# Attention with two MoE layers on one core: the last keys turned by a full-array matmul, one layout for g, row numbers copied earlier

### What does this kernel compute?

```python
def _attn_ref(q, k, v, cap):
    scores = np.matmul(q, k.transpose(0, 1, 3, 2)) / np.sqrt(q.shape[-1])
    scores = cap * np.tanh(scores / cap)
    scores = scores - np.max(scores, axis=-1, keepdims=True)
    attn = np.exp(scores)
    attn = attn / (np.sum(attn, axis=-1, keepdims=True) + 1e-09)
    return np.matmul(attn, v)

def _moe_ref(x, w_in, w_out):
    r = np.maximum(x @ w_in, 0.0)
    return (r * r) @ w_out

def _moe2_ref(x, w_gate, w1, w2):
    logits = x @ w_gate
    # walk all (token, expert) pairs from the largest logit down; a pair is taken
    # if the token is free and the expert has fewer than N / E tokens
    ...
    for e in range(E):
        mask = assigned == e
        out[mask] = np.maximum(x[mask] @ w1[e], 0.0) @ w2[e]
    return out

def reference(...):
    x = _attn_ref(...)        # as rows of 768
    return _moe2_ref(_moe_ref(x, w_in, w_out), w_gate, w1, w2)
```

### Which lines change?

Four things are changed.

- In `turn_qk` the fourth block of k holds 64 columns of output. It was a transpose of 64 rows against the 64x64 identity; it is now an ordinary f32 matmul of all 128 rows against the first 64 columns of the 128x128 identity (the other 64 rows meet zeros of the identity).
- g of two neighbouring units lies as [part, k, 448 tokens], where it was three chunks of 128 tokens and a rest of 64, each with parts and k of its own. With it `g_hi` and `g_lo` are one instruction for each step instead of two, and `gate` has one matmul of 224 columns where it had one of 192 and one of 32.
- The order of the 14 tiles of `down`, the rows of each store and the row scales follow: most tiles are now 128 successive rows of a pair, stored in two runs where half of them had four. The first weight load of expert 0 waits for four tiles instead of three.
- In `gather_rows` the copy of the first row numbers stands ahead of the wait for the last stores.

```diff
-        TILES = [(p, i) for p in (0, 1) for i in range(3)] + [(0, 3), (1, 3)] + [(p, i) for p in (2, 3) for i in range(3)]
+        TILES = [(0, 0), (0, 1), (0, 2), (0, 3), (1, 0), (1, 1), (1, 2), (2, 0), (2, 1), (2, 2), (1, 3), (3, 0), (3, 1), (3, 2)]
 
         def y_runs(t):
             p, i = TILES[t]
             if i == 3:
-                return [(32 * q, 32, 2 * p + q // 2, 2 * (q % 2) + 1, 80) for q in range(4)]
-            spans = (((0, 64, 0, 0),), ((0, 48, 0, 64), (48, 16, 1, 0)), ((0, 64, 1, 16),))[i]
-            return [(64 * s + row, n, p, 2 * s + c, first) for s in range(2) for row, n, c, first in spans]
+                return [(0, 64, 2 * p, 3, 48), (64, 64, 2 * p + 1, 3, 48)]
+            return (((0, 112, p, 0, 0), (112, 16, p, 1, 0)),
+                    ((0, 96, p, 1, 16), (96, 32, p, 2, 0)),
+                    ((0, 80, p, 2, 32), (80, 48, p, 3, 0)))[i]
...
-            for t in range(3):
+            for t in range(4):
                 store_y(t)
-            sp.wait_ge(s_G2, 2 * 3)
+            sp.wait_ge(s_G2, 2 * 4)
             load_w(0, 0, s_w1l, s_w1L, w1p, KD)
...
             pool.sem_inc(s_free, 1)
-            for t in range(NTILE - 4, NTILE):
-                hold(s_yw[t % 4], y_written(t))
             hold(s_ids, 1)
 
             def gather_rows(e):
                 hold(s_tT, 3 * e)
                 pool.tensor_copy(row_idx[0:TP], ids[0:TP, bass.ds(2 * e, 2)]).then_inc(s_gidx, 1)
                 hold(s_gidx, e + 1)
+                if first(e):
+                    for t in range(NTILE - 4, NTILE):
+                        hold(s_yw[t % 4], y_written(t))
                 for c in range(2):
...
-                act.activation(g_main_of(u, 0, 4 * j, 4), h_main_of(u, 4 * j, 4), ACT.Copy)
-                act.activation(g_rest_of(u, 0, 4 * j, 4), h_rest_of(u, 4 * j, 4), ACT.Copy).then_inc(s_gH, 1)
+                act.activation(g_of(u, 0)[:, 4 * j:4 * j + 4], h_of(u)[:, 4 * j:4 * j + 4], ACT.Copy).then_inc(s_gH, 1)
...
-                dve.tensor_tensor(g_main_of(u, 1, 4 * j, 4), h_main_of(u, 4 * j, 4), g_main_of(u, 0, 4 * j, 4), ALU.subtract)
-                dve.tensor_tensor(g_rest_of(u, 1, 4 * j, 4), h_rest_of(u, 4 * j, 4), g_rest_of(u, 0, 4 * j, 4),
+                dve.tensor_tensor(g_of(u, 1)[:, 4 * j:4 * j + 4], h_of(u)[:, 4 * j:4 * j + 4], g_of(u, 0)[:, 4 * j:4 * j + 4],
                                   ALU.subtract).then_inc(s_gL, 1)
...
                     for cc in range(NC):
-                        rows = min(n, S - cc * n)
-                        last = pe.transpose(psum[:, turn_bank(P + 2, m), cc * n:cc * n + rows], qk_rows[m][0:rows, cc].rearrange("p h d -> p (h d)"),
-                                            ident[0:rows, 0:rows])
+                        columns = min(n, S - cc * n)
+                        out, rows = psum[:, turn_bank(P + 2, m), cc * n:cc * n + columns], qk_rows[m][0:n, cc].rearrange("p h d -> p (h d)")
+                        if columns == n:
+                            last = pe.transpose(out, rows, ident[0:n, 0:n])
+                        else:
+                            last = pe.matmul(out, rows, ident[:, 0:columns], start=True, stop=True)
                     last.then_inc(s_tr, 1)
...
-                        pe.matmul(psum[32 * j:32 * j + 32, BANK_LT, 0:192], wog[:, k, :], g_main_of(u, z, k, 1).rearrange("p k i t -> p (k i) t"),
-                                  start=(k < 4 and z == 0), stop=False)
-                        last = pe.matmul(psum[32 * j:32 * j + 32, BANK_LT, 192:UT], wog[:, k, :], g_rest_of(u, z, k, 1).rearrange("p k t -> p (k t)"),
-                                         start=False, stop=(k >= KF - 4 and z == 1))
+                        last = pe.matmul(psum[32 * j:32 * j + 32, BANK_LT, 0:UT], wog[:, k, :], g_of(u, z)[:, k, :],
+                                         start=(k < 4 and z == 0), stop=(k >= KF - 4 and z == 1))
...
                         if i < 3:
-                            last = pe.matmul(psum[:, BANK_Y + q % 4, 0:HALF], g_chunk(p, i)[:, x, k, :], w_split[:, k, z, columns], **flags)
+                            last = pe.matmul(psum[:, BANK_Y + q % 4, 0:HALF], g_pair(p)[:, x, k, i * 128:(i + 1) * 128], w_split[:, k, z, columns], **flags)
                         else:
                             for r in range(2):
-                                last = pe.matmul(psum[64 * r:64 * r + 64, BANK_Y + q % 4, 0:HALF], g_rest(2 * p + r)[:, x, k, :],
+                                last = pe.matmul(psum[64 * r:64 * r + 64, BANK_Y + q % 4, 0:HALF], g_pair(2 * p + r)[:, x, k, 384:PAIR_T],
                                                  w_split[:, k, z, columns], **flags)
```

More of the change, by code:

```diff
@@ L63 @@
 PAIR_WORDS = 2 * G_WORDS
-CHUNK = KF * 128
-REST_WORDS = KF * 64
+PAIR_T = 2 * UT
 def build(nc, q_d, k_d, v_d, cap_d, win_d, wout_d, wgate_d, w1_d, w2_d, out_d, y_d):
@@ L91, in h_of, with g_pair, g_of @@
             return view(slot(u + 2), G_WORDS).rearrange("p (k t) -> p k t", k=KF)
[L93 to L116, removed]
+        def g_pair(pair):
+            return view(slot(2 * pair), PAIR_WORDS, F16).rearrange("p (z k t) -> p z k t", z=2, k=KF)
+        def g_of(u, z):
+            return g_pair(u // 2)[:, z, :, u % 2 * UT:(u % 2 + 1) * UT]
         X0 = slot(6)
@@ L399, in y_runs @@
             if i == 3:
-                return [(32 * q, 32, 2 * p + q // 2, 2 * (q % 2) + 1, 80) for q in range(4)]
-            spans = (((0, 64, 0, 0),), ((0, 48, 0, 64), (48, 16, 1, 0)), ((0, 64, 1, 16),))[i]
-            return [(64 * s + row, n, p, 2 * s + c, first) for s in range(2) for row, n, c, first in spans]
+                return [(0, 64, 2 * p, 3, 48), (64, 64, 2 * p + 1, 3, 48)]
+            return (((0, 112, p, 0, 0), (112, 16, p, 1, 0)),
+                    ((0, 96, p, 1, 16), (96, 32, p, 2, 0)),
+                    ((0, 80, p, 2, 32), (80, 48, p, 3, 0)))[i]
         def y_scale_of(t):
             p, i = TILES[t]
-            return y_rows_inv[:, 4 + p:5 + p] if i == 3 else y_rows_inv[:, p:p + 1]
+            if i == 3:
+                return y_rows_inv[:, 4 + p:5 + p]
+            return y_rows_inv[:, p:p + 1] if i == 1 else y_inv[:, 2 * p + i // 2:2 * p + i // 2 + 1]
         def y_written(t):
@@ L558, in _ @@
                 reload_wout(a)
-            for t in range(3):
+            for t in range(4):
                 store_y(t)
-            sp.wait_ge(s_G2, 2 * 3)
+            sp.wait_ge(s_G2, 2 * 4)
             load_w(0, 0, s_w1l, s_w1L, w1p, KD)
-            for t in range(3, 7):
+            for t in range(4, 7):
                 store_y(t)
@@ L1075, in row_scales @@
                 for pair in range(4):
[L1076 to L1081, removed]
+                    dve.tensor_copy(y_rows_inv[0:96, pair:pair + 1], y_inv[0:96, 2 * pair:2 * pair + 1])
+                    dve.tensor_copy(y_rows_inv[96:128, pair:pair + 1], y_inv[96:128, 2 * pair + 1:2 * pair + 2])
+                    part = slice(64 * (pair % 2), 64 * (pair % 2) + 64)
+                    last = dve.tensor_copy(y_rows_inv[part, 4 + pair // 2:5 + pair // 2], y_inv[part, 2 * pair + 1:2 * pair + 2])
                 last.then_inc(s_yv, 1)
```

### Where does the old version spend its time?

The page is one execution under the profiler, slowest core; times in us unless marked ns, Lnnn a source line. Parts: engine busy times, 40 slices in busy tenths (PEclk is TensorE's granted clock), DMA queues, the critical chain, the costliest instruction groups (busy, mean ns, idle before and its releaser), DMA issues.

```text
span 1071.0 us, 24157 instructions
## 1 busy us (share of the span) xinstructions
PE 1032.8 (96%) x8956; PEld 751.1 (70%) x8956; DVE 823.3 (77%) x1735; ACT 591.5 (55%) x974; POOL 197.8 (18%) x319
## 2 busy tenths in 40 slices
PE   6999999999999999999999999999986999999996
PEld 3444444444469999999976666766656889888895
DVE  5899998999967666665686667666677899999971
ACT  5888887898846233333362011313215688877791
POOL 3444443444320000000000000000002132212211
PEclk9999999999999999999999999999997999999999
DMA  3752211121034000000241310401047566677401
GB/s 93 205 144 58 66 54 53 51 59 53 18 107 140 2 2 2 2 1 2 90 149 32 133 31 16 149 15 31 16 147 258 190 232 233 254 271 283 160 14 51
DMA packets 66977, 103.48 MB, mean 97 GB/s; under 512 B 14672, under 2 KB 44624, under 8 KB 66896
## 3 DMA queue, kind: packets, MB, share of 16 engines
q1 hardware_dynamic: 64336, 91.34, 26.1%
q0 software_dynamic: 2560, 11.01, 3.4%
HBM read 91.32 MB, written 11.01 MB: 96 GB/s over the span
## 4 chain that ended last, share of the span: by engine, by line
PE 83%; DVE 9%; issue 4%; ACT 1%; DMA 1%; POOL 1%; SPq 0%; DVEq 0%; POOLq 0%; ACTq 0%
PE psum L1483 21%; PE psum L1669 17%; PE psum L1777 10%; PE psum L1763 9%; PE psum L1528 6%; PE psum L1513 5%; PE psum L1537 5%; PE psum L1672 3%; DVE arena L1045 2%; PE psum L1702 2%; PE psum L1558 2%; DVE arena L1037 1%; PE psum L1745 1%; DVE arena L1382 1%; DVE arena L1372 1%
## 5 line engine op out<-in xcount | busy, mean ns | idle before, releaser
L1483 PE MATMUL psum<-arena 128*128 128x224 f16 x2304 | 224.3, 259 | 1.1 <-DVE arena L1017 1.0
L1483 PEld LDWEIGHTS psum<-arena 128*128 128x128 f16 x2304 | 219.7, 98 | 5.0 <-issue 2.6
L1669 PE MATMUL psum<-arena 128*128 128x384 f16 x1152 | 195.1, 326 | 0.0
L1669 PEld LDWEIGHTS psum<-arena 128*128 128x128 f16 x1152 | 108.0, 98 | 66.8
L605 POOL TENSOR_SCALAR arena<-arena 128x448 f32<-128x448 f32 x168 | 105.4, 638 | 163.1 <-DVE arena L1027 163.1
L1777 PE MATMUL psum<-arena 128*112 128x384 f16 x768 | 127.1, 326 | 0.4 <-issue 0.4
L737 ACT ACTIVATE arena<-arena 128x448 f32<-128x448 f32 x168 | 125.6, 750 | 1.0 <-DVE arena L1047 1.0
L820 ACT ACTIVATE arena<-psum,arena 128x384 f32<-128x384 f32 x28 | 16.2, 580 | 186.1 <-PE psum L1669 145.1
L1763 PE MATMUL psum<-arena 128*128 128x224 f16 x1152 | 114.2, 262 | 3.8 <-DVE arena L1408 2.0
L1777 PEld LDWEIGHTS psum<-arena 128*112 128x112 f16 x768 | 99.3, 130 | 24.8 <-issue 0.7
L1763 PEld LDWEIGHTS psum<-arena 128*128 128x128 f16 x1152 | 111.6, 99 | 6.1 <-DVE arena L1408 2.4
(11 more groups left out here) (239 smaller groups left out, 1415.1 us busy)
## 6 DMA issues: line engine op xcount, KB each, us to landing
arena<-moe_w SPq DMA_DIRECT2D x16, 3072.0 KB, 12.4
arena<-moe_w_out SPq DMA_DIRECT2D x32, 384.0 KB, 3.9
arena<-moe_w_in SPq DMA_DIRECT2D x16, 384.0 KB, 4.4
arena<-q SPq DMA_DIRECT2D x24, 224.0 KB, 2.7
arena<-v SPq DMA_DIRECT2D x24, 192.0 KB, 2.4
y_rows<-arena SPq DMA_DIRECT2D x16, 192.0 KB, 2.7
arena<-k SPq DMA_DIRECT2D x24, 96.0 KB, 2.6
arena<-k SPq DMA_DIRECT2D x48, 48.0 KB, 2.3
```

Source lines behind the costliest of these rows:

```text
L1483: last = pe.matmul(out, w_split[:, f, z, k * 128:(k + 1) * 128], x[u % 2][:, k, :], start=(k == 0 and m == 0), stop=(k == KD - 1 and m == 2))
L1669: last = pe.matmul(psum[:, BANK_Y + q % 4, 0:HALF], g_chunk(p, i)[:, x, k, :], w_split[:, k, z, columns], **flags)
```

### How long did it take before?

| | us |
|---|---|
| time, median of 3 | 1071.33 (1071.13 to 1072.37) |
| profiled execution, its time | 1072.75 |
| profiled execution, its span | 1071.0 |
| TensorE matmul busy | 1032.8 (96%) |
| TensorE weight load busy | 751.1 (70%) |
| VectorE busy | 823.3 (77%) |
| ScalarE busy | 591.5 (55%) |
| GpSimd busy | 197.8 (18%) |

### Faster or slower?

New time over old: 0.996, so close to no change.

| | before | after |
|---|---|---|
| time, median of 9 | 1071.33 (1070.5 to 1075.38) | 1068.95 (1068.2 to 1070.22) |
| profiled execution, span | 1071.0 | 1067.3 |
| TensorE matmul busy | 1032.8 | 1030.2 |
| VectorE / ScalarE busy | 823.3 / 591.5 | 819.7 / 588.9 |
| instructions | 24157 | 23613 |

The ratio is 0.996 (95% interval 0.9948 to 0.9971), so 3.1 to 5.6 us less by the ratio; the medians of the two columns are 2.4 us apart. The median of the kernel before is a low one here: 80 more executions of it, taken beside the later experiments, have a median of 1073.8 us. The forecast was 5.5 us less and 1065.8 us.

What follows compares the result with a forecast made beforehand. TensorE was taken to bound the kernel wherever the change acts, except the gap at 800 us, where it waits for gathered rows. Gains of 3.1 + 1.4 + 1.0 = 5.5 us gave 1065.8 us, between 1063.3 and 1069.3.

Steps and rivals of the forecast that it cites:

- largest term: In attention, the changed turn of the last keys: 0.13 us saved a pair, 24 times, 3.1 us.
- all three terms: Gains forecast: 3.1 us at the last keys in attention, 1.4 us at the gate, 1.0 us at the gather.
- the hand-over to the experts: At the gather, the 0.92 us copy of row numbers is hidden ahead of the wait, with its releases: 1.0 us, kept.
- The turn of the last keys: In attention, the 0.17 us load pause goes, the double-loading matmul costs 0.04 more: 0.13 us a pair, 3.1 us.
- The way to the other side: In attention, two-pass matmul costs 0.3 us more a pair than it saves, 7 us: 1076 us; chance of slower 0.05.
- The count of 24 pairs at full gain: In attention, the 0.13 us a pair was taken 24 times, for 3.1 us.
- The gates and the layout: Gate with half as many matmuls, same columns: 0.85 us instead of 1.02, 8 times 0.17, 1.4 us; tiles of down 0.
- the single instructions on ScalarE and VectorE: Fused splits free these engines, but TensorE waits for neither there: 0 us.

### Why was the prediction right in its range and wrong in its largest term?

The kernel became 4.3 us faster by the ratio (3.1 to 5.6), 2.4 us by the medians; the forecast was 5.5, and 1065.8 us with a range of 1063.3 to 1069.3. The measured 1068.95 us is inside the range, near its slow end. The signs of all three terms were right. One term was far too large, one a little too large, one a little too small, and the rest of the measured gain is not from any of them by the profiles. Measured one by one the parts carry 2.9 us; that the whole came as near to 5.5 as it did is luck as far as the forecast goes. Some numbers below come from filled kernels: in these TensorE's idle waits at 160 us, where the profile before shows a fall of its clock, are filled with small matmuls, so that this fall does not disturb the comparison.

**The largest cause that is shown is the hand-over to the experts.** Moving the copy of the row numbers ahead of the wait for the last stores, alone, made the kernel 1.4 us faster (ratio 0.9987, interval 0.9976 to 0.9998), 1.7 us with the filling. The forecast was 1.0 us, for the copy of 0.92 us. The two profiles show 1.25 us: from the landing of the last store to the first indirect transfer 1.02 us instead of 2.27, since with the copy the releases of four waits went ahead too. This holds in every profiled execution: 1.66 to 2.74 us in the seven with the old order (the copy itself took 0.31 to 1.38), 1.01 or 1.02 in the four with the new. The gain is kept to the end; from the first turned row to the last scatter the eleven profiled executions have 252.7 to 253.8 us with either order. By the times alone this part is not told from the next, the turn, which measured 1.2 us (0.1 to 2.4); the profiles put it first.

**The turn of the last keys was sized at 3.1 us and is worth 0.3 to 1.2.** This is the step that failed. The forecast took the pause of 0.17 us in the timeline of the weight loads as time that the matmul engine loses. In the chain of waits of the kernel before the matmuls stand back to back through this pause, so matmuls already loaded were running while nothing was loaded. The chain held the answer: the four blocks take 0.68 us there, and three full blocks of the same shape (of the probabilities) 0.48, so the 64-row block had 0.20. A full transpose in its place takes the four to 0.59 us, so 64 rows had cost 0.09 us a pair, not 0.17; the two-pass matmul takes them to 0.65, so it costs 0.06 more than the full transpose, where the forecast had 0.04. What is left is 0.03 us a pair instead of 0.13. The Trainium skill (TensorEngine Tiling (Array Packing), Key Properties) says that a change of tiling mode drains TensorE; the trace agrees that a cost sits at the 64-row block, and that block cost 0.09 us more than a full one here; that a drain is what it consists of is not shown. The way to the other side that the forecast priced, a two-pass matmul that costs 0.3 us a pair more than it saves, did not come.

**The full transpose would have been the better edit.** With it alone the kernel took 1070.51 us (ratio 0.9979, 2.3 us less), and between 50 and 97 us, where TensorE sets the pace, a pair of heads took 11.82 or 11.83 us; with the old turn it takes 11.92 there and with the matmul 11.89. The times of the two new turns are not told apart, their profiles are.

**Part of even this small gain is not kept.** A pair takes 11.89 us instead of 11.92 where TensorE sets the pace. Between 100 and 160 us, where VectorE and waits between engines do, the pairs take 12.05, 11.94 and 12.34 us before and 12.16, 11.94 and 12.33 after. From the second pair of heads to the first matmuls of the first layer the filled kernels took 269.54 us before and 269.25 after: 0.3 us for nearly the whole of attention. The count of 24 pairs at full gain was the second fault of this term.

**The gates and the layout: forecast 1.4 us, in the profiles 0.8, by the measured times not told from nothing.** A gate takes 0.89 us instead of 1.02, so 0.13 a unit and not 0.17: half as many matmuls with the same columns took 13% less, so the columns, not the number of matmuls, fill most of it. From the first matmuls of the first layer to just behind the gate of the seventh unit are 243.87 us before and 242.99 after, 0.9 us for seven gates; the eighth gives 0.1, and `down` takes about 0.2 back. The layout alone measured 0.9997 (0.9985 to 1.0009), and 0.9997 again in the filled kernels. The forecast gave nothing for the single instructions on ScalarE and VectorE, and the profile agrees: a unit became shorter by 0.12 us, no more than its gate.

**What the profiles do not carry.** Like for like the two filled kernels differ so, in us, between marks on the chain:

| stretch | before | after | difference |
|---|---|---|---|
| start to the last scores of the second pair of heads | 29.17 | 28.36 | -0.81 |
| to the first matmuls of the first layer | 269.54 | 269.25 | -0.29 |
| to just behind the gate of the seventh unit | 243.87 | 242.99 | -0.88 |
| to the issue of the last store | 256.30 | 256.42 | +0.12 |
| to the first turned row | 11.50 | 9.80 | -1.70 |
| to the last scatter | 252.66 | 253.42 | +0.76 |

The sum is 2.8 us. Of the 1.70 us at the hand-over only 0.64 are the earlier copy and the waits (1.66 to 1.02 us; the copy took just 0.31 in this execution before), 0.75 are a shorter landing of the last store (3.26 and 2.51 us) and 0.3 shorter transfers behind it. The last store landed in 2.66 to 3.93 us in the seven profiled executions with the old layout of g and in 2.51 to 2.83 in the four with the new; whether the layout shortens it is open, as the layout alone gained nothing that was measured. The first and the last row vary between executions of one kernel: the first mark lies between 28.5 and 29.9 us in the seven profiled executions with the old turn and between 27.9 and 28.6 in the four with a new one, the last stretch between 252.7 and 253.8 in all. Whether the new turn makes the start earlier, which would bring its share to the 1.2 us that it measured alone, is open: four traces against seven do not show it, though they point that way. The parts measured alone give 0.9989 x 0.9987 x 0.9997 = 0.9973, 2.9 us; the whole measured 4.3, and 4.0 with both kernels filled. The intervals of whole and parts overlap, so nothing beyond the sum of the parts is shown, and nothing rules it out.

**The larger figure comes from the long executions of the kernel before.** Its 80 later executions spread from 1070.2 to 1075.2 us, and their length goes with the mean granted clock of TensorE: the 25 at 0.986 or 0.987 took 1073.8 to 1075.2 us, the 24 at 0.990 or 0.991 took 1070.2 to 1072.4. The 17 executions with the whole change, filled or not, lie between 1067.7 and 1070.2 us, none under 0.988. Between executions at 0.990 and above the two unfilled kernels differ by 2.4 us in the mean (24 against 5), about what the profiles carry; at 0.988 and 0.989 by 4.2 (31 against 4). Over 1073.2 us are 46 of the 80, 6 of 12 with the layout alone, and none of the 34 with only the copy moved or only a new turn. With either of these two changes alone the long executions are missing. By what they go, and whether the low clock is the cause of the length or its consequence, stays open: the filled kernel before has 6 of 12 over 1073.2 us though none of them reads under 0.988.

**The fall of the clock in the profile before does not belong to the old turn.** 1.6 us of the 3.7 between the two profiled executions is one stretch at half clock (1.2 GHz) after TensorE had been idle for 1.40 and 0.91 us at 160 us. It came in four of six profiled executions of kernels with these waits, with the old turn and the new, and stayed away in two, one with the old turn and one with the whole change. That it comes by chance is likely but not shown: each of the six kernels was profiled once, and the two without the fall are the two with the copy moved, which acts only 640 us later. With the waits filled it came in none of five. Taking it away did not lower the median of the kernel before (ratio 1.0), as the filling costs 0.5 us itself and the spread is made elsewhere too. The Trainium skill (TensorE: Matmul & The Clock Gate, What's actually happening) says that the number of slow matmuls at a start differs from run to run; the trace agrees at the start of this kernel, with the numbers further down.

### What carries over to other kernels?

A pause in the weight loads is not a pause of TensorE; size a change by the chain of waits, where matmuls stand back to back, and multiply only by the rounds in which TensorE sets the pace. Everything that does not need the awaited data belongs ahead of the last wait of a hand-over, the small copies and also the other waits: in the profiles that was worth 1.25 us here, about as much as the two changes to matmuls together (0.3 and 0.8). Where the expected gains are tenths of a per cent, compare two profiles stretch by stretch and look at the granted clock before giving the difference to the code.

### What did the runs show of the hardware?

- The start of this kernel has matmuls at two speeds, and the moment at which they become fast differs between executions by about 4 us. The timeline of TensorE in the kernel before with only the new turn, and behind it in the kernel before with the copy moved and the waits at 160 us filled:

```profile
19.37 0.99 PE L1537 MATMUL psum<-arena 128*128 128x128 f32 x7
20.29 1.02 PE L1513 MATMUL psum<-arena 64*128 64x448 f32 x4
```

```profile
19.84 1.75 PE L1538 MATMUL psum<-arena 128*128 128x128 f32 x7
21.52 1.76 PE L1514 MATMUL psum<-arena 64*128 64x448 f32 x4
23.21 0.99 PE L1538 MATMUL psum<-arena 128*128 128x128 f32 x7
```

  The same seven blocks take 0.99 us in the one and 1.75 in the other, and the last scores of the second pair of heads begin at 27.94 and 29.78 us. The granted clock of the stretch windows reads 1.00 in both, so at the start the lengths of like matmuls tell more than that column.
- A copy of 112 x 2 words on GpSimd behind the wait took 0.31 us in one execution and 1.38 in another of the same code. The last store of `y_rows`, of 192 KB, landed 2.66 to 3.93 us after its issue in seven executions with the same stores. Between the same two executions the copy and the landing moved by 1.07 and 0.67 us, and the hand-over became 1.5 us longer.
